# Attention, experts and MLP in one kernel: the last head weighted in two parts, and work buffers at other offsets

**Profile.** The page is one execution under the profiler, slowest core; times in us unless marked ns, Lnnn a source line. Parts: engine busy times, 40 slices in busy tenths (PEclk is TensorE's granted clock), DMA queues, the critical chain, the costliest instruction groups (busy, mean ns, idle before and its releaser), DMA issues.

```text
span 805.6 us, 13967 instructions
## 1 busy us (share of the span) xinstructions
PE 772.0 (96%) x4117; PEld 663.2 (82%) x4118; DVE 420.0 (52%) x768; ACT 343.6 (43%) x688; POOL 360.0 (45%) x459
## 2 busy tenths in 40 slices
PE   6999999999999668999999999999999999999996
PEld 4899999999999557888888888888888888888885
DVE  5888889898888663221222223234443444343332
ACT  5878778787888522222222222222222322222221
POOL 3434433443344172999999999248000100010001
PEclk9999999999999969999999999999999999999998
DMA  6567474455464466666667766412000100010001
GB/s 175 141 171 208 109 218 114 114 137 129 111 189 115 141 207 224 189 197 207 189 197 216 235 199 193 155 55 91 13 14 14 52 1 1 1 52 1 1 0 53
DMA packets 73303, 97.24 MB, mean 121 GB/s; under 512 B 33264, under 2 KB 36080, under 8 KB 73264
## 3 DMA queue, kind: packets, MB, share of 16 engines
q1 hardware_dynamic: 62560, 76.37, 33.5%
q10 hardware_dynamic: 8544, 13.27, 5.2%
q0 software_dynamic: 2160, 7.09, 2.4%
HBM read 59.57 MB, written 19.44 MB: 98 GB/s over the span
## 4 chain that ended last, share of the span: by engine, by line
PE 86%; DVE 3%; POOL 3%; issue 2%; DMA 2%; ACT 2%; DVEq 0%; POOLq 0%; SPq 0%; ACTq 0%
PE ps_s L706 13%; PE ps_s L708 13%; PE ps_s L707 13%; PE ps_t L635 6%; PE ps_t L800 5%; PE ps_t L801 5%; PE ps_t L799 5%; PE ps_s L626 4%; PE ps_o L657 4%; PE ps_o L658 4%; PE ps_s L627 3%; PE ps_t L735 2%; PE ps_p L606 2%; POOL x_slots L557 2%; PE ps_p L591 1%
## 5 line engine op out<-in xcount | busy, mean ns | idle before, releaser
L581 POOL DMA_INDIRECT out_dram<-out_sb,token_of x12 | 11.6, 968 | 229.0 <-ACT out_sb L967 226.3
L899 ACT ACTIVATE probs<-ps_s,stats 128x768 f32<-128x768 f32 x96 | 95.3, 992 | 39.4 <-POOL stats L475 38.8
L1078 DVE TENSOR_REDUCE stats<-ps_s 128x1 f32<-128x768 f32 x96 | 91.7, 955 | 20.4 <-PE ps_s L627 18.8
L1087 DVE TENSOR_TENSOR pt_lo<-ps_t,pt_hi 128x384 fp32r<-128x384 f32 x192 | 97.3, 549 | 7.0 <-ACT pt_hi L886 5.5
L886 ACT ACTIVATE pt_hi<-ps_t 128x384 fp32r<-128x384 f32 x192 | 83.5, 489 | 3.0 <-PE ps_t L635 2.7
L635 PE MATMUL ps_t<-ident,probs 128*128 128x128 f32 x576 | 81.8, 275 | 1.1 <-DVE pt_lo L1087 1.1
L473 POOL TENSOR_SCALAR stats<-stats 128x1 f32<-128x1 f32 x96 | 21.1, 220 | 133.2 <-DVE stats L1078 133.0
L976 ACT ACTIVATE elu_e<-elu_e 128x512 f32<-128x512 f32 x48 | 30.4, 633 | 112.9 <-DVE elu_e L1304 112.9
L526 POOL TENSOR_TENSOR w_lo<-stage,w_hi 128x1024 fp32r<-128x1024 f32 x32 | 77.5, 2422 | 0.0
L526 POOL TENSOR_TENSOR w_lo<-late_stage,w_hi 128x1024 fp32r<-128x1024 f32 x32 | 77.0, 2421 | 0.0
L706 PE MATMUL ps_s<-w_hi,gT_hi 128*128 128x512 f32 x192 | 75.6, 394 | 0.0
(11 more groups left out here) (183 smaller groups left out, 1682.7 us busy)
## 6 DMA issues: line engine op xcount, KB each, us to landing
stage<-in_moe_w_dram SPq DMA_DIRECT2D x72, 256.0 KB, 3.2
late_stage<-in_moe_w_dram SPq DMA_DIRECT2D x56, 256.0 KB, 3.3
key_hi_hi<-query_hi_mask SPq DMA_DIRECT2D x30, 192.0 KB, 3.9
x_slots<-x_rows SPq DMA_DIRECT2D x19, 257.0 KB, 5.2
y_dense<-y_sb ACTq DMA_DIRECT2D x19, 256.5 KB, 3.6
xg<-x_slots ACTq DMA_DIRECT2D x16, 257.0 KB, 4.0
raw_qk<-in_q_dram SPq DMA_DIRECT2D x16, 192.0 KB, 3.3
raw_v<-in_v_dram SPq DMA_DIRECT2D x16, 192.0 KB, 2.5
```

Of the source, the lines that this page charges most:

```text
L899: a(probs[:, s % 4].rearrange("p (h c) -> p h c", h=2), ps_s[:, 2 * (s % 2):2 * (s % 2) + 2, 0:HW], ACT.Exp, bias=stats[:, 2, c], scale=st ...
L1087: v_.tensor_tensor(pt_lo[gb][where], ps_t[:, half, 0:HW].rearrange("p (t c) -> p t c", c=P), pt_hi[gb][where].bitcast(F32), ALU.subtract). ...
```

**Timings so far.**

| what | value |
|---|---|
| median of 3 runs | 806.5 us (805.67 to 808.13) |
| profiled execution | 807.32 us, span 805.6 us |
| TensorE busy | 772.0 us, 96% of the span |
| last `pt_lo` of attention ends (L1087) | about 270.4 us |
| last head's second half weighted (L657, L658) | 270.45 to 272.8 us |
| last head's logits added (L1146) | 275.42 us, next step at 275.66 |
| `chosen` made (L1164) | 276.83 us |
| first row numbers made (L1193) | 282.05 us, 0.22 us long |
| first gather issued by GpSimd (L553) | 283.24 us |
| last scatter's DMA, then `early_info` | from 303.50 us 5.47 us, from 308.99 us 3.56 us |
| TensorE waits from 290 us to the end | 3.9 us in 2 waits, the longer 2.2 us, all on `xgT_lo` (L1220) |
| granted clock, 282 to 292 us, and 297 to 560 us | 0.50 and 1.00 |

**Computes.**

```python
# B, H, S, D = 2, 8, 768, 64
mask = q_bucket[:, :, :, None] == k_bucket[:, :, None, :]
scores = np.where(mask, scale * np.matmul(q, k.transpose(0, 1, 3, 2)), -1e9)
attn = softmax(scores)                                   # rows sum to 1
x = (attn @ v).transpose(0, 2, 1, 3).reshape(1536, 512)  # 16 heads side by side

logits = x @ w_gate                                      # 8 experts
e = argmax(logits); gate = softmax(logits)[e]
x = gate * (maximum(x @ w1[e], 0) @ w2[e])               # 512 -> 1024 -> 512

h = x @ w_in                                             # 512 -> 2048
g = where(h > 0, h, exp(minimum(h, 0)) - 1)
out = g @ w_out                                          # 2048 -> 512
```

**Change tried.** The last head's second group is weighted in two parts, of 256 and of 128 columns. Its first three units are finished right after the first part, its next two once the first part is copied, its last one after the second part is copied. VectorE scales the first three units, and ScalarE the last three into `x_rows`; ScalarE issues the store to `x_tokens` ahead of the router's exponent instead of after it. The logits of the last three units are scaled and added in one operation each. A function `line` rounds an offset up to 256 bytes; it is used ahead of `xgT_hi` and of both sets of `yT`, and `x_rows` moves up by 64 bytes.

```diff
+        def line(offset):
+            return (offset + 255) // 256 * 256
-        x_rows, c = place("x_rows", [P, TT, XC], F32, max(c, keep_end + 37 * 1024 + 32))
+        x_rows, c = place("x_rows", [P, TT, XC], F32, max(c, keep_end + 37 * 1024 + 96))
-        xgT_hi, c = place("xgT_hi", [P, 2, KD, P], F32R, c)
+        xgT_hi, c = place("xgT_hi", [P, 2, KD, P], F32R, line(c))
-        yT_hi, yT_lo = [], []
+        yT_hi, yT_lo, c = [], [], line(c)
         elu_e, o3 = place("elu_e", [P, BW], F32, keep_end)
+        o3 = line(o3)
...
+            def weigh_last(cols, moved, to):
+                pe.wait_ge(lo_moved, (HEADS * 2 - 1) * 6 + moved)
+                pe.wait_ge(v_split, HEADS)
+                pe.wait_ge(o_moved, HEADS * 2 - 1)
+                for kt in range(QT):
+                    v_pair = v2[1][:, kt].rearrange("p a d -> p (a d)")
+                    mm(to, v_pair, pt_hi[1][:, kt, cols], start=kt == 0, stop=False)
+                    last = mm(to, v_pair, pt_lo[1][:, kt, cols], start=False, stop=kt == QT - 1)
+                last.then_inc(weighted, 1)
+            def finish_last(units, bank):
+                for u in units:
+                    last = mm(bank[:, u * XR:(u + 1) * XR], o_sb[:, u * P:(u + 1) * P], finish[:, H - 1, :], start=True, stop=True)
+                return last
...
+                    if isinstance(i, int) and i == PAIRS and s == 1:
+                        weigh_last(slice(0, 2 * P), 4, ps_o[:, 0:2 * P])
+                        pe.wait_ge(prep_moved, CHUNKS - 1)
+                        finish_last(range(0, HALF), ps_p).then_inc(finished, 1)
+                    elif isinstance(i, int) and i == PAIRS and s == 2:
+                        weigh_last(slice(2 * P, HW), 6, ps_s[:, 0, 0:P])
+                        pe.wait_ge(o_moved, HEADS * 2)
+                        finish_last(range(HALF, QT - 1), ps_t[:, 1]).then_inc(finished, 1)
+                    elif isinstance(i, int) and i == PAIRS and s == FINISH_AT:
+                        pe.wait_ge(o_moved, HEADS * 2 + 1)
+                        finish_last([QT - 1], ps_t[:, 0]).then_inc(finished, 1)
...
+            pe.wait_ge(last_rows, HALF)
             find_rows(0)
...
+                    if isinstance(i, int) and i == PAIRS and s == 2:
+                        act.wait_ge(weighted, HEADS * 2)
+                        a(o_sb[:, HW:HW + 2 * P], ps_o[:, 0:2 * P], ACT.Copy).then_inc(o_moved, 1)
+                        act.wait_ge(weighted, HEADS * 2 + 1)
+                        a(o_sb[:, HW + 2 * P:S], ps_s[:, 0, 0:P], ACT.Copy).then_inc(o_moved, 1)
+                        act.wait_ge(inverted, HEADS)
+                        act.wait_ge(slots_clear, ST * 16)
+                        act.wait_ge(logits_moved, HEADS + 1)
+                        for u in range(HALF, QT):
+                            if u == QT - 1:
+                                act.wait_ge(rt, 1)
+                            a(x_rows[:, QT + u, DM - D:DM], ps_t[:, u // (QT - 1) ^ 1, u * XR:u * XR + D], ACT.Copy,
+                              scale=inv[:, u:u + 1]).then_inc(last_rows, 1)
+                        act.wait_ge(last_rows, HALF)
+                        act.wait_ge(prep_moved, CHUNKS)
+                        act.dma_start(x_token_rows[:, QT:TT, DM - D:DM], x_rows[:, QT:TT, DM - D:DM]).then_inc(x_stored, 16)
...
             act.wait_ge(rt, RT_SHIFTED)
             a(route[:, 3], route[:, 2], ACT.Exp).then_inc(rt_exp, 1)
-            act.wait_ge(prep_moved, CHUNKS)
-            act.dma_start(x_token_rows[:, QT:TT, DM - D:DM], x_rows[:, QT:TT, DM - D:DM]).then_inc(x_stored, 16)
...
-            dve.wait_ge(logits_moved, HEADS)
-            step(v_.tensor_tensor(LG[:, QT:TT], LG[:, QT:TT], logit_parts[:, H - 1, QT:TT], ALU.add))
+            for u in range(HALF, QT):
+                dve.wait_ge(finished, HEADS + (2 if u == QT - 1 else 1))
+                last = v_.scalar_tensor_tensor(LG[:, QT + u], ps_t[:, u // (QT - 1) ^ 1, u * XR + D:(u + 1) * XR], inv[:, u:u + 1],
+                                               LG[:, QT + u], ALU.mult, ALU.add)
+                if u == QT - 2:
+                    last.then_inc(logits_moved, 1)
+            step(last)
...
-            dve.wait_ge(slots_clear, ST * 16)
-            v_.tensor_tensor(x_rows[:, QT:TT, DM - D:DM], ps_p[:, 0:QT * XR].rearrange("p (t c) -> p t c", c=XR)[:, :, 0:D],
-                             inv[:].rearrange("p (t o) -> p t o", o=1).to_broadcast([P, QT, D]), ALU.mult).then_inc(prep_moved, 1)
```

More of the change, by code:

```diff
@@ L240, in attention_moe_mlp @@
         scale_ready, scored, max_found, bias_ready, exp_done = sem("scale_ready"), sem("scored"), sem("max_found"), sem("bias_ready"), sem("exp_done")
-        guarded, inverted = sem("guarded"), sem("inverted")
+        guarded, inverted, last_rows = sem("guarded"), sem("inverted"), sem("last_rows")
         turned, hi_moved, lo_moved = sem("turned"), sem("hi_moved"), sem("lo_moved")
@@ L646, in body @@
                         turn_qk(0, ps_p)
-                    if live(i, s, 5, 2 * HEADS, 3) and (s - 5) % 3 < 2:
+                    if isinstance(i, int) and i == PAIRS and s == 1:
[9 more added lines that the diff above has]
+                        finish_last([QT - 1], ps_t[:, 0]).then_inc(finished, 1)
+                    elif live(i, s, 5, 2 * HEADS, 3) and (s - 5) % 3 < 2 and not (isinstance(i, int) and i == PAIRS and s > 2):
                         g, part = (s - 5) // 3, (s - 5) % 3
@@ L660, in body @@
                             last.then_inc(weighted, 1)
-                    if u == FINISH_AT and has_last(i, j):
+                    if u == FINISH_AT and has_last(i, j) and not (isinstance(i, int) and i == PAIRS):
                         pe.wait_ge(prep_moved, chunks_before(h) + (3 if has_next(i, j) else 0))
@@ L891, in body @@
                         move_qk(j, h + 2, 0, ps_p)
-                    if live(i, s, 6, 2 * HEADS, 3) and u == 3:
+                    if live(i, s, 6, 2 * HEADS, 3) and u == 3 and not (isinstance(i, int) and i == PAIRS):
                         move_out(i, s)
@@ L990, in _ @@
             act.sem_inc(hid_moved, 1)
-            act.wait_ge(weighted, HEADS * 2)
+            act.wait_ge(weighted, HEADS * 2 + 1)
             for c in range(EC // 2):
@@ L1061, in move_rows @@
                                  scale.to_broadcast([P, QT, E]), ALU.mult).then_inc(logits_moved, 1)
-                if isinstance(i, int) and i == PAIRS:
-                    return
                 v_.tensor_tensor(x_rows[:, ds(hf // H * QT, QT), ds(hf % H * D, D)], made_rows[:, :, 0:D],
@@ L1098, in body @@
                             v_.tensor_reduce(LG[:, QT:TT], logit_parts[:, 0:H - 1, QT:TT].rearrange("p h t e -> p t e h"), AX.X, ALU.add)
-                        move_rows(i, h - 1)
+                            dve.wait_ge(inverted, HEADS)
+                            dve.wait_ge(finished, HEADS)
+                            first_rows = ps_p[:, 0:HALF * XR].rearrange("p (t c) -> p t c", c=XR)
+                            scale = inv[:, 0:HALF].rearrange("p (t o) -> p t o", o=1)
+                            v_.tensor_tensor(logit_parts[:, H - 1, QT:QT + HALF], first_rows[:, :, D:XR], scale.to_broadcast([P, HALF, E]),
+                                             ALU.mult).then_inc(logits_moved, 1)
+                            v_.tensor_tensor(x_rows[:, QT:QT + HALF, DM - D:DM], first_rows[:, :, 0:D], scale.to_broadcast([P, HALF, D]),
+                                             ALU.mult).then_inc(prep_moved, 1)
+                            dve.wait_ge(logits_moved, HEADS)
+                            v_.tensor_tensor(LG[:, QT:QT + HALF], LG[:, QT:QT + HALF], logit_parts[:, H - 1, QT:QT + HALF], ALU.add)
+                        else:
+                            move_rows(i, h - 1)
             for q, (test, size) in enumerate(((ABOVE, 1.0), (NOT_ABOVE, 1.0), (NOT_ABOVE, -BIG), (ABOVE, -BIG))):
```

**Estimate beforehand.** The prediction took the serial chain (last head, router, first gather, scatter) to bound the kernel up to the fourth tile, then the pace of products. Head 1.5, block 1 1.4 and expert tiles 1.0 sum to 3.9 us: 802.6, range 801.0 to 805.0.

**Outcome.** New time over old: 0.9952, so close to no change.

| what | before | after |
|---|---|---|
| median of 7 runs | 806.17 us (804.81 to 808.13) | 802.43 us (800.99 to 804.45) |
| ratio | | 0.9952, 95% interval 0.9937 to 0.9968 |
| profiled execution | 807.32 us, span 805.6 us | 804.45 us, span 802.7 us |
| TensorE busy | 772.0 us | 770.9 us |
| logits' last step ends, next step begins | 275.66 us | 273.82 us |

The kernel is 3.7 us faster by the medians, 3.9 by the ratio. The profiled execution of the changed kernel is the slowest of its seven, so its trace shows 2.9 us of that.

A forecast was written before the change was run, and what follows sets the result against it.

The forecast's parts named there:

- the serial chain up to the fourth tile: Last head, router, first gather, scatter: ends last at the fourth tile's 2.2 us wait; its gain lasts to the end.
- The head: Last head to router: units finished and columns weighted earlier, logits near 274.1 us instead of 275.64, 1.5 us gained.
- the store ties with the row numbers: Before the first gather: store to x_tokens leaves about 3 us sooner, 4.63 us to landing; row numbers then bind, 1.5 us earlier.
- Block 1: Inner products of block 1, turned rows 192 bytes off the weights' grid: 0.234 us to block 0's 0.227, 1.4 us gained.
- The expert tiles: xgT and hidT 192 bytes off: some 800 products after the fourth tile's wait gain 0.002 us each, 1.6, counted 1.0.
- The doubt: Expert tiles: offset may not explain the whole pace, as weights are also addressed by register; 1.0 us counted of 1.6.

**Why the prediction was right, and where it was not.**

Forecast were 802.6 us, 3.9 under the 806.5 of the first three runs; measured were 802.43 us, 3.7 under the 806.17 of seven. The main cause is the sum of two things that the change does separately. The products are faster for the places of their operands: with the placement alone the kernel gained 2.7 us (ratio 0.9966, 0.9951 to 0.9982). From the fifth expert tile to the end the changed kernel's trace shows 2.1 us of it; this rest takes 481.9 to 482.7 us in the three traces with the old places and 479.6 to 480.9 in the four with the new ones. And the chain from the last head to the scatter is shorter, as is the load of the first tiles' gates behind it: with the head's new order alone the kernel gained 2.9 us (0.9964, 0.9950 to 0.9978).

- The prediction took it that the serial chain up to the fourth tile sets the end, and that TensorE never waits again after it. In the changed kernel's trace this held: the fourth tile's first product starts 2.4 us sooner, behind a wait of 2.4 us, and later TensorE waits only 0.4 us once. It does not hold for every kernel with the new head. With the store moved 0.9 us later, and with the head alone, TensorE does not wait there at all, so by these traces a still shorter chain would bring nothing there.
- The head: forecast were logits near 274.1 us and 1.5 us gained. The logits' sum was done at 273.8, 1.8 us sooner. 0.3 of it was lost at once, as the thirteen products that count tokens took 0.81 us instead of 0.56, with the granted clock of 270 to 280 us at 0.74 instead of 0.92 (with the placement alone, and so the old head, they took 0.80 us too). The first gather came 1.5 us sooner, as forecast. Not forecast was that of these 1.5 us only 0.7 reach the load of the gates, as GpSimd's gathers and scatters lost 0.3 and the last scatter's DMA took 6.03 us instead of 5.47.
- That the store ties with the row numbers in the kernel before, and that these bind afterwards, was right: issued 0.9 us later than in the changed kernel, the store cost nothing (801.54 us, ratio 0.9931). Its landing was mis-sized: issued 3.2 us sooner than in the kernel before, it took 5.8 us instead of 4.63 and landed at 280.35 us, 2.0 us sooner. In one kernel with the same head it took 6.27 us, landed level with the row numbers (280.70 us) and was the last thing that the gather waited for. So the row numbers bind, but by less than forecast.
- Block 1: forecast were 192 times 0.007 us, given as 1.4 (the product is 1.3). Inner products went from 0.2333 to 0.2267 us, 1.3 in 192, and three steps of the block from 17.06 to 16.79 us, 1.4 over sixteen; the outer products went from 0.2288 to 0.2278. Right.
- The expert tiles are the mis-sized term: forecast was 1.6 us if their offset explained the whole distance between 0.229 and 0.227, counted as 1.0. Measured were 12.32 to 12.28 us a tile, 0.6 to 0.7 in all. The doubt was well placed but its reason was wrong, since weights addressed by a register started no later (0.2276 against 0.2274 us). The rest down from 0.2285 to 0.2267 stays unexplained. That the operand's offset counts was right, and its size depends on it: moved to 64 bytes off, the same tile took 12.52 us.
- Missing from the forecast was the load of the first tiles' gates, 3.6 us in the kernel before and 1.8 in the changed one. In the kernel before a 16 KB packet of code ran for 0.93 us in the middle of it, and 24 of the 384 gate packets landed over a microsecond behind the rest. In the changed kernel that packet runs 4 us ahead of the load. With 28 waits that were already satisfied added to TensorE's program in the kernel before, and nothing else, the packet came 3 us behind the load's start, the load took 1.9 us, and the kernel gained 1.3 us (0.9984, 0.9967 to 1.0000). In all nine traces the load took 3.6 to 3.9 us where the packet started among the gates' packets (twice) and 1.8 to 1.9 us elsewhere. So that the packet lengthens the load is well supported, though the late gate packets account for only 1.2 of the 1.7 us; in the total time it is only likely. Why the packet moves as it does is open: the waits were expected to bring it earlier, and it came 2.3 us later.
- Against it stood, in the profiled execution, nine products at half clock behind the wait at the fourth tile: from its first product to the fifth tile's turn 10.5 us instead of 9.0. So the forecast's total hit closer than its terms. In the trace, 0.7 us of the chain and 1.7 of luck with the code packet make the 2.4 us at the fourth tile, 1.6 of them go to the clock, and 2.1 come from the placement: 2.9 us.

What stays open: the two parts alone add up to 5.6 us, the changed kernel measured 3.7, and each of these three intervals is 1.2 us wide to either side. With both parts and the store 0.9 us later the kernel gained 5.6 us (0.9910 to 0.9953), so the 3.7 may lie low. The lower clock shows between 306 and 320 us in three of the nine traces: the changed kernel, the placement alone (0.60 from 314 to 317 us, with the old head) and a kernel with the new head and the experts' operands 64 bytes off (0.66 from 308 to 311 us). So it is not tied to the new head, but how often it comes, and so how much of the 1.6 us is in a median, was not tried.

**What to carry to other kernels.**

When TensorE is busy all the way, compare the distance between starts of equal products in different stages; 0.007 us in each of 192 products was worth 1.3 us here, and the place of an operand relative to the weights within 256 bytes, found from the declared sizes, explained it. Take a small latency-bound load on the critical chain as fragile: where a code packet of 16 KB ran among its packets it took twice its time, and 28 waits more in TensorE's program moved that packet off it. And before a store or copy is moved forward, look at what its consumer waits for besides: here store (282.34 us) and row numbers (282.27 us) were level in the kernel before, so by these rows moving one alone could have brought nothing.

**What the runs showed of the hardware.**

- A fp32r product of 512 columns starts 0.2267 us after the last one at best, and 0.229 to 0.2334 when its stationary or moving operand starts at another offset within 256 bytes than the weights, its other operand. The expert products do not reach the best value with equal offsets either (0.2285). 64 bytes off is worse than 192 for a stationary operand (0.2333 against 0.229), and better for a moving one (0.230 to 0.232 against 0.2333). Other offsets, and both operands off by the same distance, were not tried, so whether the distance or the 256-byte grid itself counts is open. The Trainium skill ("TensorE: Matmul & The Clock Gate", Back-to-back issue gap) gives about 216 ns between isolated products of 512 columns at full clock, and about 131 ns in a stream of weight loads and products; these traces show no stretch of the MLP or the experts under 226 ns, and by the measurement that is what a sum should use here.
- Code arrives in packets of 16 KB (24 packets, 0.39 MB, in the span), about every 28 us in the MLP, where 28 us hold some 123 products with as many weight loads; by this rhythm it is TensorE's. The Trainium skill ("Advanced Engine Details and Errata", ISA Cache) puts a cache line at 16 KB or 256 instructions; the traces agree, with 16,384 bytes a packet and some 246 products and loads between two.
- A packet of code takes 0.9 to 1.6 us, and 8-byte packets under way with it come late: the last gate packet ended 0.5 us after the first began without it, and 1.7 to 1.8 us after with it.
- A weighting product of 128 columns starts every 0.11 us, one of 256 columns every 0.12 and one of 384 every 0.17, so cutting a group from 384 to 128 columns saved a third of its time and not two thirds.
